# Attention scores in two alternating row tiles, with three products and no spreading transfers

## The edit

Head 0 lies in rows 0 to 63 and head 1 in rows 64 to 127 of the split tiles. Scores are now taken straight from these with 64 contraction rows a head, in three products (high by high, high by low, low by high), the two heads in turn; low by low is left out. The tail unit keeps 128 rows and has three products. The spreading transfers and their buffers go, the split tiles are doubled. Head 1's mask is done in two halves of 288 keys, with a semaphore between them and two row sums that are added later. TensorE starts the first halves of both heads' scores after head 0's mask and the first half of head 1's, and the second halves after all of it. The groups of turning and splitting stand at other units, and two of the three splits on VectorE come behind the masks. The first pairs' preparation changes likewise.

```diff
+PRODUCTS = ((0, 0), (0, 1), (1, 0))
-        q_hi, q_lo = (at(n, [P, WIDE], F32R) for n in ("q_hi", "q_lo"))
-        k_both = at("k_both", [P, 2, SEQ], F32R)
-        q_st = [at(f"q_st{i}", [P, 2, WIDE], F32R) for i in range(2)]
-        k_st = [at(f"k_st{i}", [P, 2, 2, SEQ], F32R) for i in range(2)]
+        q_split = [at(f"q_split{i}", [P, 2, WIDE], F32R) for i in range(2)]
+        k_split = [at(f"k_split{i}", [P, 2, SEQ], F32R) for i in range(2)]
...
         def group_of(n, j):
-            if (n, j) == (0, 0):
-                return 1, 2
-            m, g = n + 2, j - 2
-            return (m, g) if g >= 0 and m < PAIRS else None
+            if n == 0 and j < GROUPS_PREP:
+                return 1, j
+            ahead, g = {1: (1, 2), 2: (2, 0), 4: (2, 1)}.get(j, (0, 0)) if n else (2, j - GROUPS_PREP)
+            return (n + ahead, g) if ahead and n + ahead < PAIRS else None
...
-                    spread_q(sp, n + 1, 1 - par)
-                    spread_k(sp, n + 1, 1 - par)
...
+            def scores(n, par, j):
+                queries, keys = q_split[par], k_split[par]
+                if j == 0:
+                    pe.wait_ge(split_lo, GROUPS_PREP * (n + 1))
+                started = not (static(n) and j == 0)
+                if started:
+                    pe.wait_ge(probs_ready, tile_no(*before(n, j)) + 1)
+                if j == MAIN:
+                    for s in range(2):
+                        for i, (q, k) in enumerate(PRODUCTS):
+                            last = mm(bank[:, S_BANK[0] + s, 0:HALF], queries[:, q, j * P:(j + 1) * P],
+                                      keys[:, k, s * HALF:(s + 1) * HALF], i == 0, i == len(PRODUCTS) - 1)
+                    last.then_inc(scores_ready, 1)
+                    return
+                m, above = before(n, j) if j else (n - 1, MAIN - 1)
+                if started:
+                    pe.wait_ge(half_ready, MAIN * m + above + 1)
                 for s in range(2):
+                    if s and started:
+                        pe.wait_ge(probs_ready, tile_no(m, above, 1) + 1)
+                    pieces = ((TAIL, HALF, 0), (0, TAIL, MAIN * P)) if s == 0 else ((0, HALF, HALF - TAIL),)
+                    for i, (q, k) in enumerate(PRODUCTS):
+                        ends = i == len(PRODUCTS) - 1
+                        head_0 = mm(bank[:, S_BANK[0] + s, 0:HALF], queries[0:HEAD, q, j * P:(j + 1) * P],
+                                    keys[0:HEAD, k, s * HALF:(s + 1) * HALF], i == 0, ends)
+                        for x, (lo, hi, at_k) in enumerate(pieces):
+                            head_1 = mm(bank[:, S_BANK[1] + s, lo:hi], queries[HEAD:P, q, j * P:(j + 1) * P],
+                                        keys[HEAD:P, k, at_k:at_k + hi - lo], i == 0 and x == 0, ends and x == len(pieces) - 1)
+                head_0.then_inc(scores_ready, 1)
+                head_1.then_inc(scores_ready, 1)
...
-                V.scalar_tensor_tensor(out=probs[:, h * SEQ:(h + 1) * SEQ].rearrange("p (s n) -> p s n", s=2),
-                                       in0=bank[:, S_BANK[h]:S_BANK[h] + 2, 0:HALF], scalar=thresh[:, j, h:h + 1],
-                                       in1=exps[h][:, :, :], op0=ALU.is_ge, op1=ALU.mult,
-                                       accum_out=row_sum[:, j, h:h + 1]).then_inc(probs_ready, 1)
+                for s in range(2) if h else (slice(0, 2),):
+                    to = probs[:, h * SEQ:(h + 1) * SEQ].rearrange("p (s n) -> p s n", s=2)
+                    got = bank[:, S_BANK[h]:S_BANK[h] + 2, 0:HALF]
+                    last = V.scalar_tensor_tensor(out=to[:, s, :], in0=got[:, s, :], scalar=thresh[:, j, h:h + 1],
+                                                  in1=exps[h][:, s, :], op0=ALU.is_ge, op1=ALU.mult,
+                                                  accum_out=row_sum[:, j, h + s:h + s + 1] if h else row_sum[:, j, 0:1])
+                    if h and s == 0:
+                        last.then_inc(half_ready, 1)
+                last.then_inc(probs_ready, 1)
...
-                    if job:
+                    if job and soon:
                         split(job[0], job[0] % 2, job[1])
                     for h in heads_of(j):
                         mask(n, j, h)
+                    if (n, j) == (0, 0):
+                        scale_emb()
+                    if job and not soon:
+                        split(job[0], job[0] % 2, job[1])
```

More of the change, by code:

```diff
@@ L63 @@
 BIG = 1.0e30
-Q_LOADS, V_LOADS, SPREADS = 16 * 3, 16 * 4, 16 * 8
-K_LOADS_FIRST, K_LOADS = 16 * 2, 16 * 5
+Q_LOADS, K_LOADS, V_LOADS = 16 * 3, 16 * 2, 16 * 4
 TURN_AT = 2 * SEQ // MAIN
+PRODUCTS = ((0, 0), (0, 1), (1, 0))
 ROUTES = ((0, 4), (4, 4), (8, 5), (13, 4), (17, 1))
@@ L152, in build @@
         thresh = at("thresh", [P, UNITS, 2])
-        row_sum = at("row_sum", [P, UNITS, 2])
+        row_sum = at("row_sum", [P, UNITS, 3])
         row_eps = at("row_eps", [P, UNITS, 2])
@@ L217, in build @@
         FIRST_BANKS = (5, 6, 0)
-        SECOND_BANKS = (6, 7)
-        ALPHA_AT = 256
+        PARAM_BANK, EMB_AT, ALPHA_AT = 1, 288, 320
         RANK_AT = TURN_AT + TURNED
@@ L237, in build @@
         split_hi = sem("split_hi")
-        spread_in = [sem(f"spread_in{i}") for i in range(2)]
         split_lo = sem("split_lo")
@@ L243, in build @@
         exp_done = sem("exp_done")
+        half_ready = sem("half_ready")
         probs_ready = sem("probs_ready")
+        eps_part = sem("eps_part")
         eps_ready = sem("eps_ready")
@@ L366, in load_pieces, with load_k @@
             eng.dma_start(dst.rearrange("p (j n) -> p j n", j=src.shape[1]), src).then_inc(piece_in[c // 2 % 2], 16)
[L368 to L385, removed]
+        def load_k(eng, n, par, after_main=None):
+            eng.dma_start(kraw[par][:, 0:MAIN, :, :], k_p[n][:, 0:MAIN * P, :].rearrange("h (p j) d -> p j h d", j=MAIN))\
+                .then_inc(k_in[par], 16)
+            if after_main:
+                eng.wait_ge(*after_main)
+            eng.dma_start(kraw[par][0:TAIL, MAIN, :, :], k_p[n][:, MAIN * P:SEQ, :].rearrange("h r d -> r h d")).then_inc(k_in[par], 16)
         def load_q(eng, n, par, after_main=None, between=None):
@@ L396, in load_q @@
                 eng.dma_start(qraw[par][h * TAIL:(h + 1) * TAIL, MAIN, h, :], q_p[n][h, MAIN * P:SEQ, :]).then_inc(q_in[par], 16)
[L398 to L429, removed]
         block = ctx.enter_context(nc.Block())
@@ L584, in small_steps @@
                     hs = len(heads_of(j))
-                    pool.wait_ge(probs_ready, tile_no(n, j, hs - 1) + 1)
-                    nc.gpsimd.tensor_tensor(row_eps[:, j, 0:hs], row_sum[:, j, 0:hs],
-                                            guard[:, 0:1].to_broadcast([P, hs]), ALU.add).then_inc(eps_ready, 1)
+                    pool.wait_ge(probs_ready, tile_no(n, j) + 1)
+                    if j < MAIN:
+                        pool.wait_ge(half_ready, MAIN * n + j + 1)
+                    eps = nc.gpsimd.tensor_tensor(row_eps[:, j, 0:hs], row_sum[:, j, 0:hs],
+                                                  guard[:, 0:1].to_broadcast([P, hs]), ALU.add)
+                    if j < MAIN:
+                        eps.then_inc(eps_part, 1)
+                        pool.wait_ge(eps_part, MAIN * n + j + 1)
+                        pool.wait_ge(probs_ready, tile_no(n, j, 1) + 1)
+                        eps = nc.gpsimd.tensor_tensor(row_eps[:, j, 1:2], row_eps[:, j, 1:2], row_sum[:, j, 2:3], ALU.add)
+                    eps.then_inc(eps_ready, 1)
                     if 1 <= n <= PIECES and j < MAIN:
@@ L683, in prep @@
                 if g < 2:
-                    pe.wait_ge((k_in if g else q_in)[par], k_loads(n) if g else Q_LOADS * (half + 1))
+                    pe.wait_ge((k_in if g else q_in)[par], (K_LOADS if g else Q_LOADS) * (half + 1))
                 jobs = [((qraw, kraw)[g], c) for c in range(MAIN)] if g < 2 else [(qraw, MAIN), (kraw, MAIN)]
@@ L688, in prep @@
                 last.then_inc(qk_turned, 1)
-            def first_scores(j, h):
-                rows = slice(h * HEAD, (h + 1) * HEAD) if j < MAIN else slice(0, P)
-                queries, keys = q_parts(0), k_parts(0)
-                for s in range(2):
[L695 to L732, removed]
@@ L752, in turn_last_keys @@
                 else:
-                    pe.wait_ge(split_lo, GROUPS_PREP + len(SECOND_BANKS))
+                    pe.wait_ge(split_lo, GROUPS_PREP)
                 turn(bank[:, M_BANK, P:2 * P], probs[:, MAIN * P:WIDE]).then_inc(probs_turned, 1)
@@ L815, in pair @@
                         turn_out(*((n, j - 3) if j >= 3 else (n - 1, j + UNITS - 3)))
+                    if (n, j) == (0, 1):
+                        turn_params()
                     if more:
-                        scores(*nxt, 0)
-                        if nxt[3] < MAIN:
-                            scores(*nxt, 1)
+                        scores(nxt[0], nxt[1], nxt[3])
                     turn_probs(n, j, 0)
```

(51 more changed lines are left out.)

## The program it belongs to

```python
# attention: batch 4, heads 8, seq 576, head_dim 64
scores = np.matmul(q, k.transpose(0, 1, 3, 2)) / 8
thresh = scores.max(-1, keepdims=True) - tau
scores = np.where(scores >= thresh, scores, -1e9)
attn = np.exp(scores - scores.max(-1, keepdims=True))
attn = attn / (attn.sum(-1, keepdims=True) + 1e-9)
x = np.matmul(attn, v)            # to [2304, 512]
# then each token goes to one of 8 experts (512 -> 1024 -> 512, relu, gated),
# and all tokens through a second layer 512 -> 2048 -> 512 with a leaky relu
```

## The kernel as it stood

| what | value |
|---|---|
| time, median of 3 runs | 1081.12 us (1080.12 to 1083.11) |
| profiled execution | 1083.15 us, its span 1081.5 us |
| TensorE matmul busy over the span | 1018.4 us (94%) |
| VectorE busy | 534.4 us (49%) |
| ScalarE busy | 382.7 us (35%) |
| between 200 and 300 us: TensorE, VectorE, ScalarE busy | 95.48, 81.27, 65.69 us |
| granted TensorE clock between 60 and 360 us | 1.00 |
| 288-column score products, all lines of that tile | 113.7 us busy, 696 records |

### One profiled run, no edit

The page is one execution under the profiler, slowest core; times in us unless marked ns, Lnnn a source line. Parts: engine busy times, 40 slices in busy tenths (PEclk is TensorE's granted clock), DMA queues, the critical chain, the costliest instruction groups (busy, mean ns, idle before and its releaser), DMA issues.

```text
span 1081.5 us, 19425 instructions
## 1 busy us (share of the span) xinstructions
PE 1018.4 (94%) x6493; PEld 891.8 (82%) x6494; DVE 534.4 (49%) x1205; ACT 382.7 (35%) x812; POOL 347.8 (32%) x457
## 2 busy tenths in 40 slices
PE   6999999999999579999999998999999999999995
PEld 5788888888888468888888887989999899998994
DVE  5587887888787612222222225544444444444441
ACT  4466666666666222222232222322121121111211
POOL 2133335212112399799768191001010010100101
PEclk9899999999999879999999998999999999999998
DMA  6466677667544265566464255001000010000000
GB/s 172 98 151 147 149 186 187 167 151 200 134 100 128 92 213 198 160 198 209 158 205 155 85 165 195 25 5 40 21 30 20 10 39 19 29 0 0 30 1 29
DMA packets 102663, 116.26 MB, mean 108 GB/s; under 512 B 70268, under 2 KB 70300, under 8 KB 102084
## 3 DMA queue, kind: packets, MB, share of 16 engines
q1 hardware_dynamic: 86884, 84.49, 28.9%
q0 software_dynamic: 5168, 18.02, 4.8%
q10 hardware_dynamic: 10544, 12.88, 3.7%
HBM read 68.53 MB, written 18.82 MB: 81 GB/s over the span
## 4 chain that ended last, share of the span: by engine, by line
PE 61%; POOL 3%; issue 2%; DVE 1%; DMA 1%; ACT 0%; ACTq 0%; POOLq 0%; DVEq 0%
PE bank L671 58%; PE bank L674 3%; POOL ring L558 1%; POOL ring L556 1%; DMA y_got<-y_sorted 1%; POOL x_sorted L597 0%; ACT exps L1001 0%; DVE probs L1227 0%; POOL out L662 0%; DMA x_sorted<-zero_row,zero_pos 0%; DVE neg_max L1216 0%; DVE x_lo L1509 0%; DVE X L1259 0%; ACTq L1129 0%; DVE xT_lo L1477 0%
## 5 line engine op out<-in xcount | busy, mean ns | idle before, releaser
L671 PE MATMUL bank<-x_hi,ring 128*128 128x384 f32 x768 | 213.7, 341 | 2.8 <-DVE x_lo L1509 2.8
L671 PE MATMUL bank<-ring,g_hi 128*128 128x512 f32 x576 | 179.0, 391 | 0.0
L1160 ACT ACTIVATE g_hi<-act 128x384 fp32r<-128x384 f32 x96 | 50.4, 525 | 307.3 <-DVE act L1568 307.3
L558 POOL TENSOR_TENSOR ring<-stage,ring 128x2048 fp32r<-128x2048 f32 x32 | 147.3, 4603 | 4.7
L671 PEld LDWEIGHTS bank<-x_hi,ring 128*128 128x128 f32 x768 | 142.2, 190 | 6.1 <-issue 3.1
L1001 ACT ACTIVATE exps<-bank,neg_max 128x576 f32<-128x576 f32 x144 | 102.1, 741 | 113.1 <-DVE neg_max L1216 112.8
L1565 DVE TENSOR_SCALAR neg<-bank,alpha_col 128x384 f32<-128x384 f32 x96 | 59.2, 617 | 149.2 <-PE bank L671 149.2
L671 PE MATMUL bank<-x_lo,ring 128*128 128x384 f32 x384 | 130.1, 339 | 0.0
L671 PEld LDWEIGHTS bank<-ring,g_hi 128*128 128x128 f32 x576 | 106.9, 188 | 18.3
L1227 DVE SCALAR_TENSOR_TENSOR probs<-bank,thresh,exps 128x576 f32<-128x576 f32 x144 | 112.5, 814 | 14.9 <-ACT exps L1001 9.6
L671 PE MATMUL bank<-k_st,q_st 128*128 128x288 f32 (+5 forms) x696 | 113.7, 313 | 5.2 <-DVE probs L1227 3.8
(11 more groups left out here) (183 smaller groups left out, 1455.9 us busy)
## 6 DMA issues: line engine op xcount, KB each, us to landing
stage<-in_moe_w SPq DMA_DIRECT2D x32, 1024.0 KB, 5.4
k_st<-k_both SPq DMA_DIRECT2D x60, 288.0 KB
x_row<-x_sorted ACTq DMA_DIRECT2D x23, 296.0 KB
y_sorted<-y_row ACTq DMA_DIRECT2D x21, 256.5 KB, 3.3
q_st<-q_hi SPq DMA_DIRECT2D x30, 160.0 KB
q_st<-q_lo SPq DMA_DIRECT2D x30, 160.0 KB
y_got<-y_sorted POOLq DMA_DIRECT2D x18, 256.0 KB, 3.0
qraw<-in_q SPq DMA_DIRECT2D x16, 256.0 KB, 3.2
```

What stands on the lines that cost most here:

```text
L558: nc.gpsimd.tensor_tensor(lo, src, hi.bitcast(F32), ALU.subtract).then_inc(piece_lo, 2)
L671: return nc.tensor.matmul(dst, lhsT, rhs, start=start, stop=stop)
L1160: nc.scalar.activation(g_hi[f % 3][:, :], act2[f % 2][:, :], ACT.Copy).then_inc(g_hi_ready, 1)
```

## Expected

It took the ring of TensorE and VectorE in two-head units as the bound: 2.25 us more a pair, some 0.95 less, net +1.3, about 20 us in 15 pairs, start-up equal. Forecast 1098 us, 8 in 10 between 1073 and 1122.

## Timing with the edit

Run time went up by 1.8%.

The changed kernel took 1101.07 us (median, 1100.3 to 1102.78), beside 1082.11 us of the kernel before on the same chip: a ratio of 1.0179, with a 95% interval of 1.0158 to 1.0201. It is slower by 19 us. Its profiled execution has a span of 1098.6 us, against 1081.5.

A forecast was written before the change was run, and what follows sets the result against it.

The forecast's parts named there:

- faster side: Attention phase: VectorE's lost wait is smaller than counted, TensorE's row sets the pace, 1066 us; faster by over 0.3%: chance 0.27.
- a longer ring of TensorE and VectorE in two-head units: Attention, two-head units: 1.98 us from first mask to VectorE where 1.20 stood; three units pay 0.75 us, 2.25 a pair.
- the second half of the scores: Two-head units: second halves start only when the second mask is wholly done; half passes take 1.18 us after the first mask.
- TensorE saves 0.3 us a unit if the row tiles run together: Attention scores: a quarter of score columns goes, 24 us over 16 pairs were TensorE alone the limit; overlap assumed.
- The tail unit and the moved splits bring 0.95 us a pair: Tail products shorten by 0.3 us, splits of about 0.7 us move behind masks, no spreading wait: some 0.95 us less.
- Start-up left equal: First pairs, before the steady state: start-up was taken as unchanged, with the loss counted over 15 pairs.

## Looking back

### Why the prediction was right

The prediction was 1098 us (1073 to 1122) and slower with a chance of 0.66; the kernel took 1101.07 us against 1082.11. Direction and main cause hold. The sum was right in part by luck: two of its terms were wrong and nearly cancelled, and the relief of TensorE on which its faster side stood did not exist.

**The main cause, a longer ring of TensorE and VectorE in two-head units: right.** A unit's scores, maximum, exponential and mask follow one another, and the next unit's scores wait for the mask. In the changed kernel head 0's scores start 1.41 us after its mask does instead of 1.19, and free VectorE 1.26 us after they start instead of 0.83. The three steps between two-head units went from 12.30 to 14.26 us a pair, 1.96 us more (0.65 for the later start, 1.27 for the later signal), where 2.25 was forecast. That this ring sets the time was shown in the kernel before: with only head 0's signal moved behind head 1's products, 0.54 us later, it took 1110.43 us instead of 1082.26. And in the changed kernel, with head 0's last product one place earlier in the program and the same work, the time fell to 1093.83 us.

**The parts of that term: half right.** The prediction put the weight on the second half of the scores, which waits for head 1's whole mask: 1.18 us for the two half passes, then 0.80 us until VectorE goes on. The passes are done 0.87 us after head 0's mask (314.50 to 315.37), as each starts a little before the one ahead ends, and VectorE goes on 0.98 us after that. Nor is that wait what takes the time. Where there is none, out of the tail unit, the scores take just as long, 1.26 us:

```profile
310.18 0.48 PE L631 MATMUL bank<-turner,outT 128*128 128x144 f32 x2 [0.69 <-DVE probs L1168]
...
310.59 1.34 PE L631 MATMUL bank<-k_split,q_split 64*128 64x288 f32 x15
...
311.85 0.31 DVE L1202 TENSOR_TENSOR X<-bank,row_inv 128x144 f32<-128x144 f32 x1 [0.98 <-PE bank L631]
```

What takes the time is that head 0 now has six products where it had four (1.03 against 0.79 us), and that its signal waits for a product of head 1 which stands ahead of it (0.18 us). The later start, 0.22 us a step, has two causes that fall together, each enough for it: the wait for half of head 1's mask, and the change from a full-width product to a 64-row one. The halves and their wait alone, put into the kernel before, cost 0.18 us a step and took it to 1089.26 us. Out of the tail unit, where no half mask is waited for, the first 64-row product starts 0.22 us after the last full-width record does, against 0.03 in the kernel before; with the heads one after the other and no half mask waited for anywhere, it is 0.22 us in all the two-head steps. Nor is the halving a fault in itself: with head 1's mask whole again the changed kernel took 1112.5 us.

**TensorE saves 0.3 us a unit if the row tiles run together: wrong.** They do run together: head 0's and head 1's first products start 3 ns apart, and with the heads one after the other TensorE's time for a unit's scores rises from 1.26 to 1.63 us. But the median of that time was 1.16 us before. There are fifteen products in place of eight. Head 0's six come every 0.13 us. Head 1's nine, whose first half of 288 keys is cut into 224 and 64, come at 0.22 us for such a pair and take 1.05 us from first to last start: by these records head 1's tile, with its cut pieces, sets the length. No run left the cut out, so this is read and not tested. So the products themselves save nothing (1.05 us from the first to the last start, 1.04 before), and the switches are added: 0.09 us at the return to full-width products (0.22 instead of 0.13 us), and 0.19 us at the change to 64 rows. The work of TensorE for a pair, as its busy share from 200 to 300 us times the length of a pair, went from 0.9548 x 21.08 = 20.1 us to 0.9279 x 22.91 = 21.3 us. That is more than the 21.08 us of a whole pair before, so by this estimate, in which a busy share of modelled records stands for work, no shorter ring alone would have made the change a gain in the steady state. The faster side at 1066 us, which gave TensorE's saving back in full, was not there to be had.

**The tail unit and the moved splits bring 0.95 us a pair: too much.** The steps into and out of the tail unit changed by -0.46 and +0.32 us, 0.14 us less in all. The gains themselves were nearly there: 0.36 us from the tail's six products (0.3 forecast), and 0.09 and 0.29 us in VectorE's part of the two steps. What the sum left out is the fourth two-head unit, the one after the tail: its head 0's scores too start later (0.19 us) and come with head 1's (0.42 us). The splits were priced at their duration, about 0.7 us each, but the query split lay in a stretch where VectorE waits for the exponential anyway. With both splits put ahead of the masks again the changed kernel took 1105.0 us; the whole move is worth 0.3 us a pair, all of it the key split's.

**Start-up left equal: wrong, by 9 us.** The first pair takes 24.4 us instead of 32.0, and its first mask comes 1.2 us earlier. Windows of the first microseconds (after the window its length, then busy time and records of PE, PEld, DVE, ACT and POOL, granted clock, share of the DMA engines, GB/s), first of the kernel before:

```profile
25.00:30.00 5.00, 5.00 (x33) 4.32 (x32) 1.23 (x2) 2.46 (x4) 0.38 (x2) 1.00 0.99 240
30.00:35.00 5.00, 3.17 (x24) 2.97 (x20) 2.86 (x9) 1.03 (x3) 0.39 (x2) 0.83 0.92 208
35.00:40.00 5.00, 5.00 (x32) 4.06 (x32) 2.40 (x6) 1.91 (x5) 0.39 (x2) 0.50 0.50 113
```

And of the changed kernel:

```profile
15.00:20.00 5.00, 4.13 (x26) 3.88 (x27) 3.92 (x15) 1.09 (x3) 0.76 (x4) 1.00 1.01 315
20.00:25.00 5.00, 4.33 (x53) 3.71 (x51) 4.72 (x21) 2.98 (x7) 0.80 (x4) 1.00 0.70 222
```

The nine turnings of probabilities in the kernel before, in the timeline of TensorE, are the surer sign of the clock, as its records begin only at 29.9 us there:

```profile
35.35 2.18 PE L674 MATMUL bank<-ident,probs 128*128 128x128 f32 x9
...
41.47 1.14 PE L674 MATMUL bank<-ident,probs 128*128 128x128 f32 x9
```

And in the changed kernel:

```profile
18.17 1.80 PE L634 MATMUL bank<-ident,probs 128*128 128x128 f32 x9
...
22.78 1.20 PE L634 MATMUL bank<-ident,probs 128*128 128x128 f32 x9
```

In the kernel before the records grant 1.00 from 29.9 us, where TensorE had little to do, 0.50 from 33.3 us and 1.00 again from 40.1 us; in the changed kernel they begin at 19.4 us, with 1.00, and the turnings at 18.17 us still took 1.80 us. So TensorE works mostly at its lower level (1.2 GHz) until about 40 us before, and until about 19 us after. Ahead of the rise it had been busy since 32.4 us in the kernel before, after a wait of 1.83 us for VectorE's mask, and since 15.9 us in the changed kernel. The same nine turnings take 2.18 us at one level and 1.14 at the other. The clock rises some 20 us earlier in the changed kernel. How much of the 8.8 us it makes up, and which part of the new order of the first pairs brought it, was not tried.

The sum is then -8.8 us of start-up, which was not foreseen, and +1.83 us in each of 15 pairs where +1.3 was forecast, which is 8 us more. That these two errors cancelled, so that the forecast came within 3 us, is luck; the direction and its cause are not.

### What to carry to other kernels

Where an engine that is 95% busy and an engine that is 80% busy feed each other one tile at a time, read the ring first: from a consumer's instruction through the producer to the same instruction of the next tile. Joining two tiles' work on the producer to save columns delays the first tile's signal, and that costs time even if the producer saves some. Count products and switches as well as columns, and price work that moves by the wait in which it lands, not by its duration.

### What was not expected of the hardware

- A product's signal waits for the products ahead of it in the program, also when they run in the other row tile: head 0's last product ended at 316.122 us, head 1's earlier one at 316.298, head 0's signal was raised at 316.321, and VectorE went on at 316.345. In the kernel before a signal was raised 14 ns after its product's end (median of 84). Moved one place forward, VectorE was freed 1.13 us after the scores start instead of 1.26.
- A 64-row product after a full-width one starts late: 0.22 us after the last full-width record (310.375 to 310.591) against 0.03 us between two full-width ones of 144 and 288 columns (309.454 to 309.482). Back from 64 rows to full width it was 0.22 us from start to start (316.141 to 316.357), against 0.13 (310.518 to 310.652).
- Two row tiles overlap also when one head's products all come first: head 1's first product started at 317.328 us, head 0's fourth of six at 317.454. The Trainium skill ("TensorE: Matmul & The Clock Gate", section "Part 3: Packing small matmuls — row/col tiling") says that matmuls keep program order in their starts as well. By the records of this run the starts did not.
- A product of 288 columns cut into 224 and 64 took 0.22 us in its row tile (315.338 to 315.562), where an uncut one took 0.13 (315.567 to 315.697). The first uncut one after the cut ones took 0.22 us too (315.785 to 316.005).
